# Experts' weights in four pieces, features outermost, and a rearranged routing beside a delta-rule and expert kernel

### Which function is being tuned?

```python
# attention: batch 4, heads 8, 768 steps, head size 48; k_n = k / (norm(k) + 1e-6)
y[t] = q[t] @ state
state += beta[t] * outer(k_n[t], v[t] - k_n[t] @ state)
# dense layer: x is 3072 x 384, w_in 384 x 2048, w_out 2048 x 384
x = square(maximum(x @ w_in, 0)) @ w_out
# experts: w_gate 384 x 8, w1 8 x 384 x 1024, w2 8 x 1024 x 384
e = argmax(x @ w_gate); g = softmax(x @ w_gate)[e]
out = g * (maximum(x @ w1[e], 0) @ w2[e])
```

### What does the change do?

Five things change together.

1. The experts' weights reach PE in four pieces, w1 in rows k = 0 and k = 1, 2 (1024 and 2048 columns), w2 in two halves of 1536. POOL issues three loads (512, 1024 and 1536 KB) and makes four residues, `lo_done` counts four for each expert, and PE waits twice in `up` and twice in `down`. `up` runs over k outermost and over the two halves of the features inside, so both HP banks end with the last k.
2. The lists: `mark_spots` multiplies its flags by the token number of its row, so that `parts` is only 0 or 1 and `LIST` has 32 columns instead of 62. The last tile's `mark_spots` moves from ahead of `slots` into the lists.
3. PE transposes the rows of slot 0 straight from the gathered rows, without DVE's copy.
4. Gate logits are spread over two steps, `ranks`, `choose`, `gates`, `places` and `exponentials` come one step later, and `turned` comes one step earlier.
5. `place_X`: two blocks stay with ACT, in slot 23, two go to DVE, in slot 24; ACT's `squares` moves from slot 22 to 21, DVE's `sum_squares` from 23 to 25 and `scale_values` from 25 to 26.

```diff
+NPIECE = 4
+PIECES = ((0, 0, F2), (0, F2, W1), (1, W1, W1 + WE // 4), (1, W1 + WE // 4, WE))
...
-    LIST = AUX[:, 0:2 * NSLOT]
+    LIST = AUX[:, 0:NS]
...
-                sp.wait_ge(lo_done, 2 * e + n + 1)
+                sp.wait_ge(lo_done, NPIECE * e + 2 * n + 2)
...
-            if c == 3:
+            if (n, c) in ((0, 1), (0, 3), (1, 1), (1, 3)):
                 last.then_inc(lo_done, 1)
...
-            elif s == 22 and t + 2 < NCH:
+            elif s == 21 and t + 2 < NCH:
                 squares(t + 2)
+            elif s == 23 and more:
+                place_X(t + 1, (0, 1))
...
-            elif s == 25 and more:
-                place_X(t + 1)
...
-                elif f == 4:
+                elif f == 5:
                     exponentials(dt - 1)
-                elif 8 <= f < 8 + B:
-                    turned(dt - 1, f - 8)
+                elif 7 <= f < 7 + B:
+                    turned(dt - 1, f - 7)
...
-            dve.tensor_tensor(here[t // KD][:, n:n + B, :], spots[:, :].unsqueeze(1).broadcast_to([128, B, 128]),
-                              spot[:, B * t:B * (t + 1)].unsqueeze(2).broadcast_to([128, B, 128]),
-                              ALU.is_equal).then_inc(here_done, 1)
+            mine = here[t // KD][:, n:n + B, :]
+            then(dve.tensor_tensor(mine, spots[:, :].unsqueeze(1).broadcast_to([128, B, 128]),
+                                   spot[:, B * t:B * (t + 1)].unsqueeze(2).broadcast_to([128, B, 128]), ALU.is_equal))
+            dve.tensor_tensor(mine, mine.bitcast(F32), token[:, B * t:B * (t + 1)].unsqueeze(2).broadcast_to([128, B, 128]),
+                              ALU.mult).then_inc(here_done, 1)
...
-                hit = h2[1][:, 0:NLIST * NSLOT].rearrange("p (c s) -> p c s", c=NLIST)
-                then(dve.tensor_tensor(hit, slot[:, cols].unsqueeze(2).broadcast_to([128, NLIST, NSLOT]),
-                                       slot_no[:, :].unsqueeze(1).broadcast_to([128, NLIST, NSLOT]), ALU.is_equal))
-                dve.tensor_scalar(parts[:, cols, 0, :], hit, slot_p[:, :], None, ALU.mult)
-                then(dve.tensor_tensor(parts[:, cols, 1, :], hit,
-                                       first_token[:, cols].unsqueeze(2).broadcast_to([128, NLIST, NSLOT]), ALU.mult))
-                dve.sem_inc(parts_done, 1)
+                if n == NCOL - NLIST:
+                    mark_spots(NCH - 1)
+                dve.tensor_tensor(parts[:, cols, :], slot[:, cols].unsqueeze(2).broadcast_to([128, NLIST, NS]),
+                                  slot_no[:, :].unsqueeze(1).broadcast_to([128, NLIST, NS]),
+                                  ALU.is_equal).then_inc(parts_done, 1)
...
             dve.wait_ge(listed, 1)
-            token = h2[1][:, 0:NSLOT]
-            then(dve.tensor_reduce(token, LIST.rearrange("p (o s) -> p s o", o=2), AX.X, ALU.add))
-            dve.tensor_scalar(ids[:, :], token, float(NT), None, ALU.add).then_inc(routed, 2)
+            dve.tensor_scalar(ids[:, :], LIST[:, 0:NSLOT], float(NT), None, ALU.add).then_inc(routed, 2)
...
-            elif s == 23 and t + 2 < NCH:
+            elif s == 24 and more:
+                place_X(t + 1, (2, 3))
+            elif s == 25 and t + 2 < NCH:
                 sum_squares(t + 2)
-            elif s == 25 and more:
+            elif s == 26 and more:
                 scale_values(t + 1)
...
-            if dt >= 1 and f == 3:
+            if dt >= 1 and f == 4:
                 choose(dt - 1)
-            if dt >= 1 and f == 5:
+            if dt >= 1 and f == 6:
                 gates(dt - 1)
                 places(dt - 1)
...
-            if dt >= 1 and f == 2:
-                gate_logits(dt - 1)
-            if dt >= 1 and f == 4:
+            if dt >= 1 and f in (2, 3):
+                for b in range(2 * f - 4, 2 * f - 2):
+                    gate_logits(dt - 1, b)
+            if dt >= 1 and f == 5:
                 ranks(dt - 1)
...
-            for n, (w, part) in enumerate(halves):
-                pool.dma_start(we_h[:, e % 2, part], w[e]).then_inc(hi_in[e % 2][n], 16)
-            for n, (w, part) in enumerate(halves):
+            for n, lo, hi in PIECES[:2]:
+                pool.dma_start(we_h[:, e % 2, lo:hi], w1[e][:, lo:hi]).then_inc(hi_in[e % 2][lo // F2], 16)
+            pool.dma_start(we_h[:, e % 2, W1:WE], w2[e]).then_inc(hi_in[e % 2][2], 16)
+            for p, (n, lo, hi) in enumerate(PIECES):
                 pool.wait_ge(raw_in[n], 16 * e + 16)
-                pool.wait_ge(hi_in[e % 2][n], 16 * (e // 2))
-                pool.tensor_tensor(we_l[:, e % 2, part], raw[:, part], we_h[:, e % 2, part].bitcast(F32),
+                pool.wait_ge(hi_in[e % 2][min(p, 2)], 16 * (e // 2))
+                pool.tensor_tensor(we_l[:, e % 2, lo:hi], raw[:, lo:hi], we_h[:, e % 2, lo:hi].bitcast(F32),
                                    ALU.subtract).then_inc(lo_done, 1)
...
-            after(dve, xt_done, s)
+            if not isinstance(s, int) or s > 1:
+                dve.wait_ge(xt_done, s)
...
-        fetch(0)
+        fetch(1)
         x_lo(0)
-        fetch(1)
         x_lo(1)
...
+            if isinstance(s, int) and s == 0:
+                pe.wait_ge(first_rows[0], 16)
+                x_rows = rows[:, 0, :]
...
-            for n in range(2):
-                after(pe, h_done, 2 * s - 1 + n)
-                for k in range(KD):
+            at = (e & 1) * WE
+            for k in range(KD):
+                if k < 2:
+                    pe.wait_ge(lo_done, NPIECE * e + (NPIECE + 1 + k))
+                for n in range(2):
+                    if k == 0:
+                        after(pe, h_done, 2 * s - 1 + n)
...
-                last.then_inc(up_done, 1)
+                    if k == KD - 1:
+                        last.then_inc(up_done, 1)
...
             for f in range(NF2):
                 if f % 4 == 0:
+                    pe.wait_ge(lo_done, NPIECE * e + (NPIECE + 3 + f // 4))
                     after(pe, htl_done, 2 * s + f // 4 + 1)
```

More of the change, by code:

```diff
@@ L101, in late_tiles @@
         last_x1 = sb("last_x1", [128, B, DM])
-        parts = sb("parts", [128, NCOL, 2, NSLOT], F32R)
-        sb("over_rest", [128, KD * TILE - 2 * NCOL * NSLOT + 8 * TILE + KD * TILE])
+        parts = sb("parts", [128, NCOL, NS], F32R)
+        sb("over_rest", [128, KD * TILE - NCOL * NS + 8 * TILE + KD * TILE])
         return dict(here=[here_x, sb("here_x1", [128, KD * B, 128], F32R)], last_x1=last_x1, parts=parts)
@@ L126, in front @@
     zero = h2[0][0:1, 0:DM]
-    upper, ones, back, filled, lower, steps, spots, slot_no, slot_p, first_token, gate, line, spot, slot, picked = (
-        dense[n] for n in ("upper", "ones", "back", "filled", "lower", "steps", "spots", "slot_no", "slot_p",
-                           "first_token", "gate", "line", "spot", "slot", "picked"))
+    upper, ones, back, filled, lower, steps, spots, slot_no, token, gate, line, spot, slot, picked = (
+        dense[n] for n in ("upper", "ones", "back", "filled", "lower", "steps", "spots", "slot_no",
+                           "token", "gate", "line", "spot", "slot", "picked"))
     top, total, place = dense["columns"]
@@ L936, in _ @@
         places(NCH - 1)
-        mark_spots(NCH - 1)
         slots()
@@ L1122, in down, with gate_logits @@
                 last.then_inc(down_done, 1)
-        def gate_logits(t):
-            pe.wait_ge(x1T_done, KD * t + KD)
-            after(pe, placed, t)
-            for b in range(B):
-                for m in range(KD):
-                    last = pe.matmul(AUX[:, DM + NE * b:DM + NE * (b + 1)], x1T[:, m, C * b:C * (b + 1)], wg[:, m, :],
-                                     start=m == 0, stop=m == KD - 1)
+        def gate_logits(t, b):
+            if b == 0:
+                pe.wait_ge(x1T_done, KD * t + KD)
+                after(pe, placed, t)
+            for m in range(KD):
+                last = pe.matmul(AUX[:, DM + NE * b:DM + NE * (b + 1)], x1T[:, m, C * b:C * (b + 1)], wg[:, m, :],
+                                 start=m == 0, stop=m == KD - 1)
             last.then_inc(lg_done, 1)
@@ L1159, in lists @@
                     pe.wait_ge(parts_done, c // NLIST + 1)
+                    pe.wait_ge(here_done, NCH if c == NCOL - NLIST else NCH - 1)
                 t = c // B
                 n = c % (KD * B)
-                last = pe.matmul(LIST, here[t // KD][:, n, :], parts[:, c, :, :].rearrange("p o s -> p (o s)"),
+                last = pe.matmul(LIST, here[t // KD][:, n, :], parts[:, c, :],
                                  start=c == 0, stop=c == NCOL - 1)
@@ L1239, in _ @@
         down(NCH - 1, NF1 - 1)
-        gate_logits(NCH - 1)
+        for b in range(B):
+            gate_logits(NCH - 1, b)
         pe.wait_ge(relu_done, NF1 * NCH)
@@ L1282, in weights @@
         def weights(e):
-            halves = ((w1, slice(0, W1)), (w2, slice(W1, WE)))
             first = pool.value_load(control[0:1, NSLOT + e - 1:NSLOT + e], min_val=0, max_val=NSLOT)
```

(26 more changed lines are left out.)

38 lines of the change are left out of this document (19 added, 19 removed).

### Where does the old version spend its time?

How to read it: one execution, slowest core, us unless ns; L and a number is a source line. 1 busy time by engine, 2 the same in 40 slices (tenths; PEclk the granted TensorE clock), 3 DMA queues, 4 the chain that set the end, 5 groups by cost and what they waited for, 6 DMA issues and landing times.

```text
span 1023.3 us, 25957 instructions
## 1 busy us (share of the span) xinstructions
PE 914.3 (89%) x10379; PEld 779.1 (76%) x10380; DVE 463.9 (45%) x947; ACT 432.7 (42%) x753; POOL 189.1 (18%) x129
## 2 busy tenths in 40 slices
PE   3262999999999999999999999976979999999998
PEld 3252787788778877887788788765968998889897
DVE  6989679436733674467322133142214424214221
ACT  4142645743475447534733464541313223222332
POOL 3000000000000000000000023335666614257311
PEclk9995999989999999999999999976989999999999
DMA  7014659723953386237533785507566543361200
GB/s 303 2 30 190 232 172 358 291 94 127 336 174 110 126 320 206 95 126 257 176 105 110 237 337 214 214 31 225 137 233 244 212 182 137 123 248 55 76 22 6
DMA packets 36029, 175.85 MB, mean 172 GB/s; under 512 B 4478, under 2 KB 7716, under 8 KB 30050
## 3 DMA queue, kind: packets, MB, share of 16 engines
q1 hardware_dynamic: 30242, 144.83, 40.0%
q0 software_dynamic: 5696, 29.70, 8.4%
HBM read 147.76 MB, written 28.12 MB: 172 GB/s over the span
## 4 chain that ended last, share of the span: by engine, by line
PE 74%; DVE 8%; ACT 7%; issue 6%; POOL 4%; DMA 2%; POOLq 0%; ACTq 0%; DVEq 0%
PE HP L1103 7%; PE HP L1105 6%; PE HP L1104 6%; PE ACC L1116 5%; PE ACC L1118 4%; PE ACC L1117 4%; PE HP L1433 4%; PE ACC L1455 4%; PE ACC L1456 4%; PE HP L1434 4%; PE ACC L1457 4%; PE HP L1435 4%; PE P L1007 3%; POOL rows L1278 2%; PE P L1443 2%
## 5 line engine op out<-in xcount | busy, mean ns | idle before, releaser
L446 ACT ACTIVATE relu<-HP 128x512 f32<-128x512 f32 x96 | 57.4, 598 | 235.2 <-PE HP L1105 234.9
L723 DVE TENSOR_TENSOR h_l<-h,h_h 128x512 fp32r<-128x512 f32 x96 | 66.3, 691 | 193.8 <-ACT h_h L454 193.8
L354 POOL TENSOR_TENSOR we_l<-raw_e,we_h 128x768 fp32r<-128x768 f32 x16 | 31.0, 1938 | 638.7 <-ACT we_h L480 638.7
L1103 PE MATMUL HP<-x_h,ring 128*128 128x512 f32 x288 | 122.7, 426 | 2.4 <-DVE x_l L716 2.4
L1116 PE MATMUL ACC<-h_h,ring 128*128 128x512 f32 x288 | 117.2, 407 | 2.7 <-DVE h_l L723 2.7
L1104 PE MATMUL HP<-x_h,ring 128*128 128x512 f32 x288 | 116.6, 405 | 0.0
L1105 PE MATMUL HP<-x_l,ring 128*128 128x512 f32 x288 | 116.3, 404 | 0.0
L1118 PE MATMUL ACC<-h_l,ring 128*128 128x512 f32 x288 | 113.0, 392 | 0.0
L1117 PE MATMUL ACC<-h_h,ring 128*128 128x512 f32 x288 | 112.8, 392 | 0.0
L1433 PE MATMUL HP<-we_h,xT_h 128*128 x186 | 78.5, 422 | 12.6 <-POOL we_l L1294 10.4
L1294 POOL TENSOR_TENSOR we_l<-raw_e,we_h 128x3072 fp32r<-128x3072 f32 x12 | 81.2, 6786 | 36.2 <-DMA we_h<-in_w 36.2
(11 more groups left out here) (195 smaller groups left out, 1692.4 us busy)
## 6 DMA issues: line engine op xcount, KB each, us to landing
ring<-w_scratch SPq DMA_DIRECT2D x80, 768.0 KB, 4.7
raw_e<-in_w SPq DMA_DIRECT2D x16, 1536.0 KB, 6.9
we_h<-in_w POOLq DMA_DIRECT2D x12, 1536.0 KB, 8.8
w_scratch<-ring SPq DMA_DIRECT2D x16, 768.0 KB, 4.6
kT<-in_kT SPq DMA_DIRECT2D x6, 1024.0 KB, 8.8
kk<-in_k SPq DMA_DIRECT2D x6, 1024.0 KB, 8.2
qT<-in_qT SPq DMA_DIRECT2D x6, 1024.0 KB, 9.9
vv<-in_v SPq DMA_DIRECT2D x6, 768.0 KB, 6.8
```

What stands on the lines that cost most here:

```text
L1103: pe.matmul(HP[n % 2][:, :], win_h[:, cols], x_h[:, k, :], start=k == 0, stop=False)
```

### What were the times without the change?

| what | value |
|---|---|
| time, median of 3 runs (lowest, highest) | 1021.86 us (1018.77, 1024.57) |
| the profiled execution: its time, its span | 1025.05 us, 1023.3 us |
| mean granted clock of PE | 0.953 |
| busy: PE, DVE, ACT, POOL | 914.3 us (89%), 463.9 (45%), 432.7 (42%), 189.1 (18%) |
| chain that ended last | PE 74%, DVE 8%, ACT 7%, issue 6%, POOL 4%, DMA 2% |
| six tiles of the dense part, first up of each | 102.4, 199.9, 304.8, 406.8, 508.7, 599.7 us |
| last dense matmul starts; ids written; first up of the experts | 676.3, 696.1, 703.8 us |
| one slot of the experts | 9.6 us |
| longest stops of PE inside the dense loop that are called issue | 1.7 us (L1087), 1.1 us (L1007) |

### What did the forecast say?

PE was taken to bound the kernel (89% busy, 74% of the chain of waits). Terms 10.4 + 5.9 + 5.2 + 1.7 + 5.3 + 5.1 = 33.6 us off the median before, 1021.86, gave 988 us; range 980 to 998.

### Faster or slower?

The kernel now needs 3.3% less time.

| kernel | median us (lowest, highest) | ratio to the kernel before, 95% interval |
|---|---|---|
| before | 1020.73 (1018.77, 1024.57) | |
| changed | 987.32 (986.19, 989.77) | 0.9671 [0.9636, 0.9707] |

The changed kernel is 33.4 us faster. Its profiled execution took 986.88 us, the span is 985.2, PE is busy 91% and the chain that ended last is PE to 85% (74% before).

A forecast was written before the change was run, and what follows sets the result against it.

The forecast's parts named there:

- (a): Dense part: turned(b) one ACT step earlier removes PE's 15 waits for ACT before the transposes; 10.4 us gained.
- 15 x (5.02 - 4.33): Dense part: 15 steps with a wait shrink from 5.02 us to step 7's 4.33 us; 10.4 us.
- No new wait: Dense part, first turn: places, one step later, need 5.1 us against 6.1 at the tightest, so PE does not wait.
- (b): Dense part: gate logits in two halves of 1.3 us keep the clock from dropping; 5.9 us gained, bounds 0 to 6.4.
- (c): Dense part: place_X split between ACT and DVE removes waits for h_l and x_l; 5.2 us gained, low end 2.
- Routing: Last spot to end of ids: 8.9 us instead of 10.6, 1.7 saved; the earlier mark_spots hidden with 0.5 us left.
- Expert 2: Up of expert 2: with pieces it ends T (load's issue) + 14.8 instead of + 20.7; 5.3 us gained after clock allowance.
- PE comes at T + 8: Expert 2: PE arrives 8 us after the load's issue, does k = 0 in 1.4 us, then waits 2.5 us.
- Expert 6: Up of expert 6: a wait of 0.6 us, end T (load's issue) + 14.8 instead of + 20.1; 5.1 us gained.
- Register waits: Experts' slots: two more waits on a register's value per slot cost zero; bound 0.05 us each, 3 us in 62.
- k outermost: Experts' up: same 18 matmuls, changing bank every third one; no cost.
- the slower one: Rival, experts: each register wait stops PE's sequencer until its queue is empty; 46 us over 62 waits, 1034 us; chance 0.04.

The follow-up runs named there:

- the run above: The kernel before with the change's four pieces, loads, residues, up and down, but the old dense part and routing: 1010.57 us beside 1021.17, ratio 0.9904.

### Why was the prediction right, step by step?

The time came out as forecast, 987.3 against 988, and 33.4 us less against 33.6. That the two agree so closely is luck: some terms were too high ((a) by 1.7 us) and others too low (the logits, routing and both stalls of the experts), and by the time no single effect was measured to better than some 4 us.

**(a) Turns, 10.4 predicted, 8.7 from the change itself, 8.35 in this profile.** The mechanism is right (undone alone 8.6 us by the time; 8.7 us in the steps, undone or done alone). The term was mis-sized in "15 x (5.02 - 4.33)". Step 7 was a poor base: behind the turn of each of steps 7 to 10 `up` starts with a longer matmul (0.48 us, and 0.31 to the next start, 258.92 to 259.23, against 0.39 and 0.23), and step 7 as the distance from its own start holds one such start less than steps 8 to 10 do. Those are 4.44 without any wait. The other 0.35 us are a wait that "No new wait" excluded: in tile 5 step 7 is 4.68 us long. The timelines of DVE and POOL in step 6 of it:

```profile
612.15 1.83 DVE L760 TENSOR_SCALAR total<-total 128x4 f32<-128x4 f32 x1
...
615.52 0.16 DVE L778 SCALAR_TENSOR_TENSOR spot<-line,place 128x4 f32<-128x4 f32 x1
```

```profile
612.11 1.85 POOL L356 TENSOR_TENSOR we_l<-raw_e,we_h 128x768 fp32r<-128x768 f32 x1 [3.06 <-ACT we_h L482]
```

A VectorE operation on 4 numbers a partition, 0.17 us elsewhere (658.16), takes 1.83 and ends with POOL's, 0.02 us apart. I had counted gates as 0.75 us and found 1.0 us of slack; 1.66 went to the wait for POOL, and spot is ready at 615.68, when the turn could have started at 615.4. By the Trainium skill, "SBUF — State Buffer", section "Who interferes with whom", `tensor_scalar` is one of the operations that can run in a two-port mode, and a VectorE instruction in such a mode and a GpSimd instruction block each other for a whole instruction. The row agrees with such a lock; that this operation ran in that mode no run here shows. I had weighed the lock at mark_spots alone, not at the operation whose slack was the tightest.

**(b) Logits, 5.9 predicted.** Undone alone 7.0 us in the time, 6.1 in steps 2 to 6. Right, with the clock as the cause: in the nine profiles with split logits it fell behind them in none of 45 tiles, in the four with one step in 14 of 20 (5, 4, 4 and 1), and in the tiles where it did not fall the steps were as short as with the split, to 0.2 us and but for one stop called issue. The forecast priced a fall by its long matmuls at 0.2 us each. Tile 3 of the run above, with nine such, lost 3.5 us and not 1.8: small matmuls run at the lower clock too (the 64 of L974 there take 1.98 us in place of 1.16); and the forecast counted on five falls where the number varies. The whole group of steps fell by 8.9 us in the profiles, and the rest of that is not the logits' own: in the experiments on the kernel before steps 2 to 6 are 224.6 and 221.6 us against 225.6, so what the falls of the clock take differs between executions by some 4 us. That is why a difference of two profiles overstates the part, and the ratio of many executions does not.

**(c) place_X, 5.2 predicted, 5.1 measured.** Steps 14 and 15 give 4.9 us when undone. The wait for h_l of 0.6 us that stays is the one in the last step before the routing, which the forecast had left out of its sum.

**Routing, 1.7 predicted, 2.5 in the profile.** After the last spot DVE begins parts 2.6 us later, lists take 5.3, and ids end 8.7 us after the spot, for which I had 8.9 (10.6 before). The other 0.6 us lie ahead of the spot. The four operations of the earlier mark_spots take 5.9 us; the forecast had 4.4 to 6.1 by the rows (674.18 to 678.6 or 680.3) and 7.2 by the lock. DVE's timeline:

```profile
650.49 0.68 DVE L786 TENSOR_TENSOR here_x<-spots,spot 128x512 fp32r<-128x512 f32 x1
651.20 2.22 DVE L788 TENSOR_TENSOR here_x<-here_x,token 128x512 fp32r<-128x512 f32 x1
653.35 2.29 DVE L786 TENSOR_TENSOR here_x<-spots,spot 128x512 fp32r<-128x512 f32 x1
655.68 0.69 DVE L788 TENSOR_TENSOR here_x<-here_x,token 128x512 fp32r<-128x512 f32 x1
656.53 0.19 DVE L747 TENSOR_REDUCE top<-AUX 128x4 f32<-128x32 f32 x1 [0.16 <-PE AUX L1130]
```

Choose had 0.16 us left, not 0.5: two of the four operations took 2.2 to 2.3 us beside POOL, where I took 1.47. It was still hidden. What the sum did not have is the first gather: SP's raw loads (issued at 665.52) are now 5.5 us ahead of it instead of 7.4 (689.84 before), and it landed after 5.2 us in place of 3.4. That took nothing back, as expert 2's load is issued 46.0 us after ids in both kernels.

**Expert 2, 5.3 predicted, 6.3 in the profiles.** T + 4.0 for the first piece (3.7 predicted), pieces of 2.4, 4.6, 3.5, 3.5 us, piece 2 ready at T + 11.3: all near what was worked out, and so the end of up, T + 14.4 against 14.8 without a fall of the clock. POOL's timeline (T = 716.14), then PE's:

```profile
716.14 1.15 POOL L1292 DMA_DIRECT2D we_h<-in_w  x2 [4.79 <-PE ACC L1469]
...
720.27 14.01 POOL L1297 TENSOR_TENSOR we_l<-raw_e,we_h 128x1024 fp32r<-128x1024 f32 x4 [2.45 <-DMA we_h<-in_w]
```

```profile
726.04 0.48 PE L1442 MATMUL HP<-we_h,xT_h 128*128 x1
...
727.53 0.45 PE L1442 MATMUL HP<-we_h,xT_h 128*128 x1
727.82 0.39 PE L1443 MATMUL HP<-we_l,xT_h 128*128 x1
```

The step of this term that failed is "PE comes at T + 8": it came at T + 9.9, by the late gather (the experts start 1.2 us later after ids than before) and by 11 long matmuls at the lower clock behind that start in place of 6, lost about 0.06 us at the second piece, and stood 2.4 us less than forecast. The end did not move, as the end hangs on POOL's chain and that on ids: T is ids + 46.0 in this kernel and ids + 45.9 with the early gather. With the gather early, in the kernel before with the pieces, PE comes at T + 8.4 and waits 1.5 us. In the changed kernel no pause at an expert's start dropped the clock; the 0.6 us I had set aside for that was not needed. With two pieces, after waits of 4.5 and 4.1 us, it did fall.

By the fit in the Trainium skill, "DMA: Bandwidth & Descriptors", section "Anatomy of one DMA — SWDGE (gpsimd) path", the first piece would have been there at T + 3.2, as an estimate. In the changed kernel four of the six landings of 512 KB took 3.9 to 4.2 us and the other two, of experts 3 and 7, 7.4 and 6.7; those two have slots in hand, and no wait of PE follows.

**Expert 6, 5.1 predicted, 5.6 measured.** POOL's second residue ends at T + 11.3, PE's seventh matmul starts 0.12 us after it instead of the 0.43 that I took over, and up ends at T + 14.4. That margin is thin: in the run with the doubled waits the second load of expert 6 landed after 7.6 us and PE waited 1.9. Here PE reached the wait so late that little of it remained: the seventh matmul starts 0.52 us after the sixth, where 0.23 is usual.

```profile
861.56 0.40 PE L1444 MATMUL HP<-we_h,xT_l 128*128 x1
862.08 0.50 PE L1442 MATMUL HP<-we_h,xT_h 128*128 x1
```

**What was costed at nothing.** Register waits: right, shown by the doubling. k outermost: 1.5 us of gain by the trace, inside the pieces' term, and by the time not told from zero. Of the rivals none came: the clock stayed up, the pieces landed apart, ACT and DVE kept what they gained (with (a) undone steps 14 and 15 take 46.27 us against 46.31, with (c) undone steps 7 to 10 still 104.99), and the slower one is excluded by the 124 waits. Added one by one on the kernel before, (a) and the pieces give 10.2 and 9.8 us by their ratios; taken away one by one, 8.6 and 10.4. The four large parts taken away add up to 31.1 of the 33.4 by the ratios, 29.9 by the medians. The routing as a whole and the missing copy of slot 0 were not undone.

### What carries over to other kernels?

Where PE is the bound, a short wait repeated in each step (0.4 us here, 0.58 in step length) and small matmuls that let the clock fall are worth as much as the large stalls, and each shows in step lengths of one engine's timeline more surely than in busy shares. Price a stall by the chain that sets its end, not by when the waiting engine arrives: its arrival moved by 1.9 us and the end stayed. Before calling an edit covered, take the tightest slack and ask what another engine could lock there for one whole operation.

### What did the runs show that was not expected?

24 matmuls of 8 columns in one step are followed by a fall of the clock in all five tiles of one profile, in four of five in two others and in one of five in a fourth; what else decides it stays open. A VectorE operation of 4 elements a partition can take 1.83 us instead of 0.17 beside POOL's; the kernel before has one such too, of 1.82 us. An indirect gather issued 5.5 us after 3 MB of SP's loads lands after 5.2 us, one issued 7.0 us after them after 3.8, and one issued 7.4 us after them, or ahead of them, after 3.3 to 3.4. A stop of 1.7 us called issue comes in beside_blocks of tile 1, in the kernel before (L1087) and in the changed one (L1088), and in both the clock falls behind it (8 and 7 long matmuls); in the kernel before with the pieces it is 1.9 us long and the clock stays up. What causes it was not tried.
